# Seven wide attention steps in place of eight, keys times values by pairs, and loads tied to counted products

**Trace summary.** One profiled execution on the slowest core, in us unless ns is written; L12 is line 12 of the kernel. 1 busy time (PEld: TensorE's weight loads), 2 busy tenths in 40 slices (PEclk: granted clock), 3 DMA queues, 4 the chain that ended last, 5 costly groups with the idle time before them and its releaser, 6 DMA issues.

```text
span 868.0 us, 17032 instructions
## 1 busy us (share of the span) xinstructions
PE 854.2 (98%) x6167; PEld 837.9 (97%) x6167; DVE 663.2 (76%) x1276; ACT 517.8 (60%) x1037; POOL 13.8 (2%) x54
## 2 busy tenths in 40 slices
PE   6999999999999999999999999999999999999998
PEld 4899989999999999999999999999999999999998
DVE  3877888864888895999996989895767885676673
ACT  4866665554665575666575565574556674656453
POOL 1100000000000000000000000000000000000000
PEclk9999999999999999999999999999999999999999
DMA  9683268895778881799982345785345586446286
GB/s 345 213 301 140 99 205 306 300 322 177 243 253 297 274 300 65 271 336 328 313 302 99 136 167 186 230 296 137 137 148 217 197 292 167 146 146 219 74 241 196
DMA packets 96519, 191.43 MB, mean 221 GB/s; under 512 B 6836, under 2 KB 47028, under 8 KB 96436
## 3 DMA queue, kind: packets, MB, share of 16 engines
q1 hardware_dynamic: 96356, 190.28, 64.8%
q10 hardware_dynamic: 80, 0.07, 0.0%
HBM read 147.85 MB, written 42.47 MB: 219 GB/s over the span
## 4 chain that ended last, share of the span: by engine, by line
PE 95%; DMA 2%; DVE 1%; SPq 1%; issue 1%; ACT 0%; POOL 0%; DVEq 0%; POOLq 0%; ACTq 0%
PE psum L1105 60%; PE psum L1195 16%; PE psum L1193 10%; PE psum L1141 5%; DMA q_in<-in_q_dram 1%; PE psum L1025 1%; PE psum L967 1%; DMA wo<-wo_dram 1%; PE psum L986 1%; PE psum L1049 1%; PE psum L1010 1%; SPq L683 0%; DVE normed L1671 0%; SPq L698 0%; DVE sum_sq L1638 0%
## 5 line engine op out<-in xcount | busy, mean ns | idle before, releaser
L1105 PE MATMUL psum<-x_hi,w_hi 128*128 128x384 f32 x1008 | 340.3, 338 | 0.0
L1105 PE MATMUL psum<-x_hi,w_lo 128*128 128x384 f32 x1008 | 337.8, 335 | 0.0
L1105 PE MATMUL psum<-x_lo,w_hi 128*128 128x384 f32 x1008 | 337.3, 335 | 0.0
L1105 PEld LDWEIGHTS psum<-x_hi,w_hi 128*128 128x128 f32 x1008 | 189.2, 188 | 3.9 <-ACT psum L1405 0.8
L1105 PEld LDWEIGHTS psum<-x_lo,w_hi 128*128 128x128 f32 x1008 | 189.3, 188 | 0.0
L1105 PEld LDWEIGHTS psum<-x_hi,w_lo 128*128 128x128 f32 x1008 | 189.2, 188 | 0.0
L1456 ACT ACTIVATE h_parts<-h 128x384 fp32r<-128x384 f32 x188 | 96.6, 522 | 77.0 <-PE psum L1195 37.7
L1751 DVE TENSOR_TENSOR w_lo<-s_raw,w_hi 128x512 fp32r<-128x512 f32 x144 | 98.8, 688 | 52.5 <-ACT w_hi L1351 52.3
L1195 PE MATMUL psum<-wo,h_parts 128*128 128x256 f32 x1134 | 136.5, 283 | 0.0
L1195 PEld LDWEIGHTS psum<-wo,h_parts 128*128 128x128 f32 x1134 | 136.4, 192 | 0.0
L1751 DVE TENSOR_TENSOR w_lo<-w_raw,w_hi 128x512 fp32r<-128x512 f32 (+1 forms) x144 | 79.6, 553 | 64.2 <-ACT w_hi L1351 64.2
(11 more groups left out here) (103 smaller groups left out, 775.4 us busy)
## 6 DMA issues: line engine op xcount, KB each, us to landing
wo<-wo_sums_dram SPq DMA_DIRECT2D x60, 512.0 KB, 4.6
wo<-wo_dram SPq DMA_DIRECT2D x57, 512.0 KB, 5.3
s_raw<-s_dram SPq DMA_DIRECT2D x48, 512.0 KB, 4.9
s_dram<-s_raw SPq DMA_DIRECT2D x24, 512.0 KB, 3.5
wo_dram<-wo SPq DMA_DIRECT2D x24, 512.0 KB, 7.0
w_raw<-in_moe_w_a_dram SPq DMA_DIRECT2D x18, 512.0 KB, 3.8
w_raw<-in_moe_w_b_dram SPq DMA_DIRECT2D x18, 512.0 KB, 4.0
wo_sums_dram<-wo SPq DMA_DIRECT2D x9, 1024.0 KB, 7.7
```

What stands on the lines that cost most here:

```text
L1105: last = pe.matmul(to[:, 0:HT], w[:, u % 2, at, c, :], xx[:, i, c, :], start=(OPENS[i] and c == 0 and n_pass == 0), stop=(c == 1 and n_pas ...
```

**Old kernel.**

| | before |
|---|---|
| median of 3 runs | 867.78 us |
| profiled execution, own time | 869.8 us |
| its span | 868.0 us |
| PE busy | 854.2 us (98%) |
| PE weight load busy | 837.9 us (97%) |
| DVE (VectorE) busy | 663.2 us (76%) |
| ACT (ScalarE) busy | 517.8 us (60%) |
| POOL (GpSimd) busy | 13.8 us (2%) |
| share of the last chain | PE 95%, DMA 2%, DVE 1%, SyncE's queue 1% |
| mean DMA rate | 221 GB/s |

**Reference program.**

```python
# q, k, v: (4 batches, 8 heads, 576, 64) f32
kv = np.einsum('bhsd,bhse->bhde', k, v)
out = np.einsum('bhsd,bhde->bhse', q, kv)
rms = np.sqrt(np.mean(out * out, axis=-1, keepdims=True) + 1e-06)
x = (out / rms * g_norm).transpose(0, 2, 1, 3).reshape(2304, 512)
x = (x @ w_a) * (x @ w_b) @ w_out                       # d_ff = 1536
y = 1 / (1 + np.exp(-(x @ w_gate))) * (x @ w_val) @ w_out2
```

**Patch.** The rest of batch 2 joins the rest of batch 1: step 8 now has four blocks and uses both banks for transposes and both for attention. So there are seven late steps, and the last one, the rest of batch 3, moves from position 49 to 45. Keys times values of batch 3 move from positions 13 and 14 to 20 to 23, one pair of heads at each. Its copies move to 24, and SyncE issues the loads of batch 2's queries and of batch 3's keys, values and queries behind named counts of finished products. (The cut hunks adapt the shapes in the helpers to a paired rest.)

```diff
@@ -73,7 +73,9 @@
 
     STEP_PARTS = [(0, ((0, 0),)), (0, ((0, 1),)), (0, ((1, 0),)), (0, ((1, 1),)), (0, ()), (1, ((0, 0),)), (1, ((1, 0),)),
                   (1, ((0, 1), (1, 1))), (1, ())]
-    STEP_PARTS += [(b, parts) for b in range(2, BATCHES) for parts in (((0, 0), (1, 0)), ((0, 1), (1, 1)), ())]
+    STEP_PARTS += [(b, parts) for b in range(2, BATCHES) for parts in (((0, 0), (1, 0)), ((0, 1), (1, 1)))] + [(3, ())]
+
+    REST_OF = {4: (0,), 8: (1, 2), len(STEP_PARTS) - 1: (3,)}
     ALL_STEPS = len(STEP_PARTS)
     LAST_STEP = [max(s for s, (of, parts) in enumerate(STEP_PARTS) if of == b) for b in range(BATCHES)]
     BLOCKS = 8
@@ -91,16 +93,21 @@
     PRODUCTS_FIRST = ((0, 0), (1, 0), (0, 3), (0, 2), (0, 1), (0, 4), (0, 6), (0, 5))
 
 
-    KV_LATE_AT = {1: (2, 0), 2: (2, 1), 13: (3, 0), 14: (3, 1)}
-    STEP_AT = {4: 7, 10: 8, 17: 9, 24: 10, 31: 11, 38: 12, 45: 13, 49: 14}
+
+    KV_LATE_AT = {1: (2, 0, (0, 1)), 2: (2, 1, (0, 1)), 20: (3, 0, (0,)), 21: (3, 0, (1,)), 22: (3, 1, (0,)), 23: (3, 1, (1,))}
+    KV_COPY_AT = {3: 2, 24: 3}
+    STEP_AT = {4: 7, 10: 8, 17: 9, 24: 10, 31: 11, 38: 12, 45: 13}
     QUERY_AT = {k - (2 if s == 8 else 0): s for k, s in STEP_AT.items()}
+
+    LOAD_KEYS_BEHIND = (9, 11, 13, 15)
+    LOAD_QUERIES_BEHIND = (3, 5), (18, 25)
     ATTEND_AT = {k + 1: s for k, s in STEP_AT.items()}
     SQUARE_AT = {k + 2: s for k, s in STEP_AT.items()}
     SUM_AT = {k + 2: s for k, s in STEP_AT.items()}
     ROOT_AT = {k + 3: s for k, s in STEP_AT.items()}
     INVERT_AT = {k + 3: s for k, s in STEP_AT.items()}
-    NORMAL_AT = {k + {7: 4, 8: 6, 13: 4, 14: 4}.get(s, 5): s for k, s in STEP_AT.items()}
-    X_AT = {k + {7: 7, 14: 6}.get(s, 8): s for k, s in STEP_AT.items()}
+    NORMAL_AT = {k + {7: 4, 8: 6}.get(s, 5): s for k, s in STEP_AT.items()}
+    X_AT = {k + {7: 7}.get(s, 8): s for k, s in STEP_AT.items()}
 
     OUT_FROM = 8
     WARM_UP = 3
@@ -189,7 +196,11 @@
 
         def blocks_of(s):
 
-            return 4 * len(STEP_PARTS[s][1]) or 2
+            return 4 * len(STEP_PARTS[s][1]) or 2 * len(REST_OF[s])
+
+        def paired(s):
+
+            return s >= LATE and blocks_of(s) > 2
 
         def groups_of(s):
 
@@ -202,7 +213,7 @@
         def q_banks(s):
             if s < LATE:
                 return (4,) if (LATE - s) % 2 == 0 else (3,)
-            return T_BANKS if blocks_of(s) == BLOCKS else T_BANKS[:1]
+            return T_BANKS if paired(s) else T_BANKS[:1]
 
         def x_banks(s):
             if s < LATE:
...
@@ -837,8 +848,6 @@
             sp.wait_ge(product_done, 2)
             spill_sums(0)
             load_unit(2)
-            for group in range(HEAD_GROUPS):
-                load_queries(2, group)
             for tau in range(ALL_TILES):
                 if tau:
                     store(tau - 1, 0)
@@ -866,19 +875,29 @@
                             spill_sums(u + 1)
                         continue
                     spill_sums(u + 1)
+                    if v == 0:
+                        for group in range(HEAD_GROUPS):
+                            sp.wait_ge(product_done, LOAD_QUERIES_BEHIND[0][group])
+                            load_queries(2, group)
                     if v == 1:
                         load_wo_sum_raw(tau, 0)
                     if v - 1 in SUMS_AT[tau] and SUMS_AT[tau][v - 1] + 1 in SUMS_AT[tau].values():
                         load_wo_sum_raw(tau, SUMS_AT[tau][v - 1] + 1)
                     if v - 2 in SUMS_AT[tau] and v < UNITS - 1:
                         spill_wo_sums(tau, SUMS_AT[tau][v - 2])
+                    if v == 1:
+                        for pair_ in range(2, HEAD_PAIRS):
+                            sp.wait_ge(product_done, LOAD_KEYS_BEHIND[pair_])
+                            load_keys(3, pair_)
                     if v < UNITS - 1:
                         load_unit(u + 3)
                     if v == 0:
-                        for pair_ in range(HEAD_PAIRS):
+                        for pair_ in range(2):
+                            sp.wait_ge(product_done, LOAD_KEYS_BEHIND[pair_])
                             load_keys(3, pair_)
-                        for group in range(HEAD_GROUPS):
-                            load_queries(3, group)
+                    if v in (1, 2):
+                        sp.wait_ge(product_done, LOAD_QUERIES_BEHIND[1][v - 1])
+                        load_queries(3, v - 1)
                     for q in steps_behind(0, v + 2):
                         load_wo_raw(0, q)
                     for q in steps_behind(0, v + 1):
@@ -952,6 +971,9 @@
 
                     for of in sorted({quarter for _, quarter in parts} or {QUARTERS - 1}):
                         pe.wait_ge(q_loaded[1][of], 16 * HEAD_PAIRS)
+                    if rest(s):
+                        for group in range(HEAD_GROUPS):
+                            pe.wait_ge(q_loaded[0][group], q_loads(2))
                 else:
                     for group in sorted({group for group, _ in parts}):
                         pe.wait_ge(q_loaded[b % 2][group], q_loads(b))
@@ -961,25 +983,26 @@
                         pe.wait_ge(qT_ready, before + 1)
                 else:
                     wait_turn(pe, "q", s)
-                blocks = [(2 * group + c, PLACES * quarter + 2 * rr) for group, quarter in parts for c in range(2) for rr in range(2)]
-                blocks = blocks or [(pair_, R - 2) for pair_ in range(HEAD_PAIRS)]
-                for n, (pair_, r) in enumerate(blocks):
+                blocks = [(b, 2 * group + c, PLACES * quarter + 2 * rr)
+                          for group, quarter in parts for c in range(2) for rr in range(2)]
+                blocks = blocks or [(of, pair_, R - 2) for of in REST_OF[s] for pair_ in range(HEAD_PAIRS)]
+                for n, (of, pair_, r) in enumerate(blocks):
                     last = pe.transpose(bank[q_banks(s)[n // 4]][:, n % 4 * P:(n % 4 + 1) * P],
-                                        q_in[:, 1 - b % 2, pair_, r * DH:(r + 2) * DH], identity[:, :])
+                                        q_in[:, 1 - of % 2, pair_, r * DH:(r + 2) * DH], identity[:, :])
                     if n % 4 == 3:
                         last.then_inc(qT_done, 1)
 
-            def keys_times_values(b, group):
-                for c in range(2):
+            def keys_times_values(b, group, pairs=(0, 1)):
+                for c in pairs:
                     pe.wait_ge(kv_loaded[2 * group + c], 32 * (b + 1))
                 if b >= EARLY_BATCHES:
-                    if group == 0:
+                    if group == 0 and 0 in pairs:
                         wait_turn(pe, "kv", b)
                 elif b or group:
                     for ready in (kv_even_ready, kv_odd_ready):
                         pe.wait_ge(ready, kv_copies(b, group - 1) if group else kv_copies(b - 1, HEAD_GROUPS - 1))
                 for r in range(R):
-                    for c in range(2):
+                    for c in pairs:
                         for i in range(2):
                             half = slice(i * DH, (i + 1) * DH)
                             keys, values = [kv_in[half, 2 * group + c, which, r * DH:(r + 1) * DH] for which in range(2)]
@@ -991,7 +1014,7 @@
             def attend(s):
                 b, parts = STEP_PARTS[s]
                 for ready in (kv_even_ready, kv_odd_ready):
-                    pe.wait_ge(ready, kv_copies(b, max((group for group, _ in parts), default=HEAD_GROUPS - 1)))
+                    pe.wait_ge(ready, kv_copies(b if parts else REST_OF[s][-1], max((group for group, _ in parts), default=HEAD_GROUPS - 1)))
                 before = before_in_bank(att_banks, s)
                 if before >= 0:
                     pe.wait_ge(normed_ready, before + 1)
@@ -1013,19 +1036,21 @@
                                         last.then_inc(att_done, 1)
                     return
                 pe.wait_ge(qT_ready, q_copies(s))
-                for head in range(GROUP):
-                    for half in range(2):
-                        rows = slice(half * ROWS, (half + 1) * ROWS)
-                        if rest(s):
-                            at = (2 * half + head // 2) * P + head % 2 * ROWS
-                            to, heads = bank[att_banks(s)[0]][rows, head * DH:(head + 1) * DH], kv[:, b % 2, half * GROUP + head, DH:P]
-                        else:
-                            at = (2 * (head // 2) + half) * P + head % 2 * ROWS
-                            to, heads = bank[att_banks(s)[0]][rows, head * P:(head + 1) * P], kv[:, b % 2, parts[0][0] * GROUP + head, :]
-                        last = pe.matmul(to, q_half[:, at:at + ROWS], heads, start=True, stop=True,
-                                         tile_position=(0, half * ROWS))
-                        if head == GROUP - 1:
-                            last.then_inc(att_done, 1)
+                for n, of in enumerate(REST_OF.get(s, (b,))):
+                    for head in range(GROUP):
```

(33 more changed lines are left out.)

**Effect.** Change in run time: +0.21%.

The changed kernel took 869.91 us (median of 10 runs, 869.16 to 871.04), the kernel before, run in turn with it, 868.01 us (10 runs, 867.57 to 868.62). The ratio is 1.0021, 95% interval 1.0013 to 1.0028: slower by about 1.9 us.

What follows compares the result with a forecast made beforehand. The prediction took TensorE to bound the kernel, with only 2.0 us of waits between 40 and 182 us. Its terms, -1.1 - 0.5 - 0.6 + 0.4 + 2.4 + 0.4, gave +1.0 us: 868.8 us, range 866.0 to 870.8.

Steps and rivals of the forecast that it cites:

- TensorE bounds the stretch, so only its own work and its 2.0 us of waits count: Between 40 and 182 us: relieving DMA, VectorE and ScalarE cannot pay more than TensorE's 2.0 us of waits.
- The last narrow step no longer waits 1.1 us for a normalisation, and h_parts are ready 0.5 us earlier: At the last narrow step and before the output products: both TensorE waits go, -1.1 and -0.5 us.
- Three switches between wide and small products fewer, -0.6 us: Three stretches of small work vanish, each switch there and back costing about 0.2 us: -0.6 us.
- A single pair keeps two tiles busy instead of four, so 36 records take 1.2 us instead of 0.6; +2.4 us for the batch: Batch 3's keys times values: one column half per stretch, so the batch takes 4.8 us rather than 2.4, +2.4.
- 67 ns for a tile's turn: Keys times values before the change: 72 matmuls round four tiles in 1.21 us, 17 ns apart, 67 ns each tile.
- The 43 ns a record: Where only two tiles take turns, 16 matmuls take 0.69 us, 43 ns apart; used for the two-tile pace.
- Two more switches, +0.4 us: Batch 3's keys times values become four stretches instead of two: +0.4 us.
- The copies of the result have one product of time, +0.4 us: After batch 3's keys times values: one product, 1.04 us, before the next transposition wants the banks; estimated +0.4 us.
- The queries of batch 2 come just in time: At the transpositions at 49.95 us: batch 2's queries, though loaded later, were expected just in time; no cost given.

**Why the outcome was slightly slower, as forecast.**

**The main cause is the split of batch 3's keys times values into single head pairs.** With the two pairs of a group put back together, and all else of the change kept, the kernel took 867.43 us against 868.34 for the kernel before (ratio 0.9986, interval 0.9978 to 0.9995), while the change in full has ratios of 1.0021 and 1.0023 in two series. The split costs about 3 us; the rest of the change gains about 1.

The forecast was 868.8 us, with 866.0 to 870.8 as its range, on a sum of +1.0 us; measured was 869.91, +1.9 us. The direction and the main mechanism came out. The forecast gave a change within 0.2% a chance of 0.42 and one beyond it on the slow side 0.34; the ratio 1.0021 lies just beyond, and its interval (1.0013 to 1.0028) holds both. Its steps one by one:

- *TensorE bounds the stretch, so only its own work and its 2.0 us of waits count.* Right. The change moved nothing outside the stretch from the second product to the first output product: what follows that stretch lasts 744.1 us in both traces.
- *The last narrow step no longer waits 1.1 us for a normalisation, and h_parts are ready 0.5 us earlier.* Right. Both waits are absent in every kernel with the seven steps. By the lengths of the products in which they lay they were worth 1.17 and 0.64 us.
- *Three switches between wide and small products fewer, -0.6 us.* Right in size, by difference. With the seven steps alone the stretch was 2.4 us shorter once pauses are taken out, 0.6 more than the two waits.
- *A single pair keeps two tiles busy instead of four, so 36 records take 1.2 us instead of 0.6; +2.4 us for the batch.* Right, and for the reason given. The traces show rounds of records 58 ns apart whether four tiles take part or two, so the 36 records of a pair need the 18 rounds that 72 needed before: 1.20 us for 1.21. (The forecast took 67 ns for a tile's turn, which is 1.21 us over 18, with the start and end of the stretch in it.) What the forecast did not see is that the +2.4 has two parts. In the kernel before, with only the matmuls' order changed so that two tiles take turns, the 72 records took 2.07 us for 1.21 and the kernel 870.11 us for 868.34. That is the tiles' part: 1.7 us. The other 0.7 us come from cutting each stretch in two, 0.33 us a cut. The 43 ns a record that the forecast read from a narrow attention step are no pace either: the start and end of a stretch weigh more over only 16 records.
- *Two more switches, +0.4 us.* Right for the products behind them (1.25 us for 1.04). With the 0.33 us above, a cut costs about 0.5 us.
- *The copies of the result have one product of time, +0.4 us.* Right in kind, short in size: the product and wait ahead of the next transposes took 1.93 us for 1.24, so 0.7.
- *The queries of batch 2 come just in time.* Right: the transposes started without a wait in every execution.

With these sizes the sum is -1.8 - 0.6 + 2.4 + 0.4 + 0.7 = +1.1 us, nearly the forecast's total; that it is so close is partly luck, for two gains were 0.2 us larger together than forecast and one cost 0.3 us. The traces say +1.2 and +1.3 us for the two profiled executions of the change, pauses taken out.

- *The missing term* is pauses of TensorE for which no semaphore is responsible. In the two profiled executions of the change they took 2.25 and 1.13 us, in that of the kernel before 0.28. The difference, 0.85 to 1.97 us, could fill the gap between +1.0 and the measured +1.9, but these two executions, of 871.04 and 870.43 us, were slower than the medians of theirs (869.91 and 869.97). One of them falls at a fixed place of the program, between the 31st and 32nd record of the first pair in both executions, with 1.49 and 0.45 us. Where the queries of batch 3 were loaded five products later the pause was absent and the kernel's ratio 1.0011.

The best explanation is late instructions. The profile shows 16 KB packets of instructions on a queue of their own, over the same transfer engines as the data. The pauses begin at fixed instructions, and in all nine pauses counted in the eight traces TensorE went on 1.3 to 1.6 us after such a packet had landed. Where the packet had landed 1.8 us or more before the same instruction, there was no pause. The pauses above 1 us came while the data queues were full or had just been, and with the queries loaded later the packet moved 2.4 to 3.4 us earlier. The Trainium skill ("Runtime: NRT & Kernel Launch", Instruction fetch mechanics) says that a sequencer refills its instruction memory in 16 KiB blocks through a DMA queue of its own, ahead of need, at a cost that is mostly hidden. The blocks agree: the page of every kernel here has 50 packets and 0.82 MB on that queue, 16 KB each. "Hidden" doesn't hold in this stretch, where a pause lasted up to 2.02 us.

The seven steps taken alone, with the loads as before, are the plainest case: two such pauses and a spell at 1.2 GHz behind the longer one took 5.25 us in the profiled execution, and the kernel became slower (869.61 us against 868.34) although its waits had gone. With the loads and the keys times values moved too, and the pairs kept together, the ratio was 0.9986; so those steps paid here only together with these moves.

What stays open: how much the pauses take in an average execution, and what decides when a packet moves. With the pairs put back together and the same loads as the change it moved 5.6 to 6.6 us earlier, and that trace has no pause, which may be one execution's luck. Moving only the queries out of the way left the seven steps at a ratio of 1.0008, with a pause of 1.55 us at the same instruction, where I had expected it gone. The keys and values were still one burst, which may be why; that wasn't tried apart. That the pauses wait for instruction packets is therefore read from place and time in the traces; that the burst of loads holds the packets back is argued and not isolated.

**What to carry to other kernels.**

Keep small matmuls going round all four tiles in one stretch: two tiles in turn run at half the pace, and each cut of such a stretch by a wide product cost about 0.5 us here. Where work is moved, look at the wait that its consumers then have, here a copy with one product of time, 0.7 us. And when a kernel bound by TensorE shows gaps with no releaser, look whether they stand at the same instruction in each trace, whether an instruction packet landed shortly before each ended, and whether a burst of loads is under way; moving that burst is worth a try before the matmuls are touched.

**What was not expected of the hardware.**

- A pause in TensorE's instruction stream, at fixed places of the program and of a length that changes from execution to execution: 1.49, 0.45 and 0 us at one instruction, 2.02 and 1.55 us at another. The 64th record of one attention stretch, in a part of the program that was alike in all, came late by 0.28 to 1.4 us in five of the eight executions, that of the kernel before among them.
- The late record started 1.3 to 1.6 us after the landing of a 16 KB instruction packet in all nine cases, while the packet itself took 0.9 to 1.8 us.
- A pause of 2.02 us was followed, 0.9 us after its end, by 3.4 us at 1.2 GHz: matmuls then started 0.31 us apart instead of 0.17, which cost 1.8 us, nearly as much as the pause. A pause of 1.55 us in a sister kernel was followed by none of this.
- Records of 64x64 matmuls start in rounds 58 ns apart, with four tiles in a round as with two of them in one column half: 15 ns a record and 29 ns. When the work passes from one column half to the other, three rounds held records of both.
